# Reordering ACT's squares, one tile copy, the last rank matmuls and the first routing table in a fused attention + MoE + MoE kernel

## The edit

Layer 0's squares of a tile's y move from the end of the tile's own slot in ACT's program to the next tile's slot, behind its relus, its exponentials and the copy of the tile after it; the squares of the layer's last tile move behind layer 1's first relus. In layer 1 the copy of the third tile (index 2) goes ahead of the second tile's exponentials. PE's last rank matmuls and counts of layer 0 are put into layer 1's first second product behind its third step instead of its second. The table of layer 0 is computed at the end of each branch of DVE's `If` instead of behind it.

```diff
--- before.py
+++ after.py
@@ -200,6 +200,8 @@
         s_pool0 = sem("s_pool0")
         s_const = sem("s_const")
         s_iota = sem("s_iota")
+        s_tab_fast = sem("s_tab_fast")
+        s_tab_gen = sem("s_tab_gen")
         s_general = sem("s_general")
         s_small = sem("s_small")
         s_gw = sem("s_gw")
@@ -1080,9 +1082,9 @@
                     act.wait_ge(L.y, i + FIRST)
                     nc.scalar.activation(tmp_b[0:UNIT, :], banks[4][UNIT:P, :], ACT.Copy).then_inc(L.yt, 1)
 
-                def squares(i):
-                    act.wait_ge(L.y, i + (1 + FIRST))
-                    act.wait_ge(L.row, i + FIRST)
+                def squares_before(L, i):
+                    act.wait_ge(L.y, i + FIRST)
+                    act.wait_ge(L.row, i + (FIRST - 1))
                     nc.scalar.activation(y_sq, y_sb, ACT.Square, accum_out=y_norm[:, :]).then_inc(L.sq, 1)
 
                 if n == 0:
@@ -1096,21 +1098,23 @@
                     emb_squares(range(2, E))
                     nc.scalar.activation(emb_root, emb_ss, ACT.Sqrt).then_inc(s_emb_rt, 1)
                     fills(range(0, 1))
-                    squares(0)
                 else:
                     act.sem_inc(L.xt, 1)
                     relu_full(0)
+                    squares_before(layers[0], end)
                     act.wait_ge(x_tile[1], EARLY * TILE_DMAS)
                     x_copy(L, 1)
                     act.sem_inc(L.yt, 1)
                     fills(range(0, 1))
                     gate_exps(0, 0)
                 relu_full(1)
-                gate_exps(1, 1)
+                if n == 0:
+                    gate_exps(1, 1)
+                    squares_before(L, 1)
                 next_copy(2)
+                if n == 1:
+                    gate_exps(1, 1)
                 act.sem_inc(L.yt, 1)
-                if n == 0:
-                    squares(1)
                 fills(range(1, E // 2))
                 if n == 1:
                     next_weights(layers[0], E - 1 + BUFS, end)
@@ -1119,16 +1123,16 @@
                         relu_full(i)
                         gate_exps(i, e)
                         next_copy(i + 1)
+                        if n == 0:
+                            squares_before(L, i)
                         act.sem_inc(L.yt, 1)
-                        if n == 0:
-                            squares(i)
                     with act.Fori(mid, end) as i:
                         relu_half(i)
                         gate_exps(i, e)
                         next_copy(i + 1)
+                        if n == 0:
+                            squares_before(L, i)
                         high_sums(i)
-                        if n == 0:
-                            squares(i)
                     if n == 0 and e < E - 1 or n == 1 and e < E - BUFS:
                         next_weights(L, n * E + e + BUFS, end)
 
@@ -1308,7 +1312,7 @@
                 dve.wait_ge(L.xt, i + FIRST)
                 squares_turned(x_g).then_inc(L.t1, 1)
 
-            def tables(n, L):
+            def tables(n, L, link):
 
                 dve.wait_ge(L.counts, 1)
                 total, fill_to = banks[7][:, 0:E], tab_f[:, FILL_ROW, :]
@@ -1499,6 +1503,7 @@
             fast = dve.value_load(fast_i[0:1, 0:1], min_val=0, max_val=1)
             with dve.If(fast > 0):
                 attention_steps(dve, step, early_work)
+                tables(0, layers[0], Chain(dve, s_tab_fast))
             with dve.Else():
                 link_general = Chain(dve, s_general)
                 for h in range(H):
@@ -1509,10 +1514,12 @@
                 early_turn(0)
                 early_valid(0)
                 early_turn(1)
+                tables(0, layers[0], Chain(dve, s_tab_gen))
 
             slots0 = 0
             for n, L in enumerate(layers):
-                tables(n, L)
+                if n == 1:
+                    tables(n, L, link)
                 slots0 = experts(n, L, slots0)
 
 
@@ -1709,7 +1716,7 @@
                         rank_rows(layers[0], end)
                         counts([pre1[:, :], hot1[:, :]])
 
-                    second_full(L, 0, w2, last_ranks, 1)
+                    second_full(L, 0, w2, last_ranks, 2)
                 w1, w2 = weights_here(n * E + 1)
                 first_full(L, 1, w1)
                 mids, ends = {}, {}
```

## The program it belongs to

```python
def _moe_ref(x, w_gate, w_output_gate, w1, w2):          # x 3072 x 512, E = 8, w1 512 x 1024, w2 1024 x 512
    logits = x @ w_gate
    e_idx = np.argmax(logits, axis=1)
    ...
    for e in range(E):
        mask = e_idx == e
        h = np.maximum(x[mask] @ w1[e], 0.0)
        ye = h @ w2[e]
        out[mask] = gate_w[mask, None] * eom[mask, e, None] * ye
    return out

def _moe2_ref(x, expert_emb, tau, w1, w2):
    xn = x / (np.linalg.norm(x, axis=-1, keepdims=True) + 1e-06)
    en = expert_emb / (np.linalg.norm(expert_emb, axis=-1, keepdims=True) + 1e-06)
    logits = xn @ en.T / tau
    expert_idx = np.argmax(logits, axis=1)
    ...
```

## Baseline

| | us |
|---|---|
| median of three runs (lowest, highest) | 1032.52 (1030.95, 1033.49) |
| the profiled execution's own time | 1030.28 |
| its span | 1028.4 |
| PE busy | 983.0 (96%) |
| PE weight loads busy | 688.8 (67%) |
| DVE busy | 663.7 (65%) |
| ACT busy | 341.3 (33%) |
| Pool busy | 190.0 (18%) |
| granted TensorE clock, share of full | 0.993 |

### Its profile

One profiled execution on the slowest core, in us unless ns is written; L12 is line 12 of the kernel. 1 busy time (PEld: TensorE's weight loads), 2 busy tenths in 40 slices (PEclk: granted clock), 3 DMA queues, 4 the chain that ended last, 5 costly groups with the idle time before them and its releaser, 6 DMA issues.

```text
span 1028.4 us, 25270 instructions
## 1 busy us (share of the span) xinstructions
PE 983.0 (96%) x6666; PEld 688.8 (67%) x6666; DVE 663.7 (65%) x2707; ACT 341.3 (33%) x1087; POOL 190.0 (18%) x406
## 2 busy tenths in 40 slices
PE   4999999999999999999999998999999999999993
PEld 3788888877656757675767675665757665676771
DVE  6788888866887877688677768544454435435332
ACT  3877777744232222222222222012121212112111
POOL 1122222421122111122111132201110111111011
PEclk9999999999999999999999999999999999999997
DMA  9976658765133515151515150456524345211100
GB/s 175 228 177 149 154 144 229 276 246 148 43 112 118 188 43 189 42 187 44 190 40 195 42 201 23 88 194 209 186 82 160 95 137 189 55 32 40 37 20 14
DMA packets 148576, 131.65 MB, mean 128 GB/s; under 512 B 96204, under 2 KB 121100, under 8 KB 146320
## 3 DMA queue, kind: packets, MB, share of 16 engines
q1 hardware_dynamic: 123136, 51.42, 21.8%
q10 hardware_dynamic: 17376, 57.75, 15.3%
q0 software_dynamic: 7984, 21.56, 6.0%
HBM read 102.52 MB, written 26.92 MB: 126 GB/s over the span
## 4 chain that ended last, share of the span: by engine, by line
PE 50%; issue 24%; DMA 12%; POOL 5%; DVE 4%; POOLq 1%; ACT 1%; SPq 0%; ACTq 0%; DVEq 0%
PE bank L1634 13%; PE bank L1644 13%; DMA bins<-q_in,sidx 11%; PE bank L1528 7%; PE bank L1580 5%; PE bank L1619 4%; PE bank L1756 4%; PE bank L1732 3%; POOL q_in L878 3%; POOL pad_p L821 2%; PE bank L1546 1%; DMA bins<-x_tok,sc_i 1%; DMA gates_w<-n_moe_w_output_gate_dram 1%; PE bank L1740 0%; POOL x_g L657 0%
## 5 line engine op out<-in xcount | busy, mean ns | idle before, releaser
L1634 PEld LDWEIGHTS bank<-x_gt,w_sb 128*128 128x128 f32 x1856 | 210.3, 192 | 8.3 <-issue 8.2
L1634 PE MATMUL bank<-x_gt,w_sb 128*128 128x128 f32 x1856 | 214.3, 277 | 0.1
L1644 PE MATMUL bank<-w_sb,h_t 128*128 128x512 f32 x464 | 204.2, 593 | 0.1
L821 POOL TENSOR_TENSOR pad_p<-zeros 128x1 f32<-128x1 f32 x159 | 34.8, 219 | 764.5 <-DVE y_two L1424 229.6
L1644 PEld LDWEIGHTS bank<-w_sb,h_t 128*128 128x128 f32 x464 | 86.2, 191 | 97.1 <-issue 96.6
L1049 ACT ACTIVATE h_t<-bank 128x256 f32<-128x256 f32 x168 | 61.5, 383 | 248.2 <-PE bank L1634 238.2
L1288 DVE STREAM_TRANSPOSE x_st<-x_g 128x512 f32<-128x512 f32 x66 | 73.1, 1108 | 53.1 <-DMA pay<-bins 42.4
L1634 PEld LDWEIGHTS bank<-x_gt,kv 128*128 128x128 f32 x832 | 94.2, 192 | 5.2 <-issue 3.5
L1634 PE MATMUL bank<-x_gt,kv 128*128 128x128 f32 x832 | 95.9, 276 | 0.8 <-ACT x_gt L987 0.8
L1644 PE MATMUL bank<-kv,h_t 128*128 128x512 f32 x208 | 93.4, 602 | 0.0
L1086 ACT ACTIVATE y_two<-y_two 128x512 f32<-128x512 f32 x32 | 20.2, 631 | 189.6 <-DVE y_two L1424 149.7
(11 more groups left out here) (206 smaller groups left out, 1359.5 us busy)
## 6 DMA issues: line engine op xcount, KB each, us to landing
w_sb<-in_moe_w_dram ACTq DMA_DIRECT2D x18, 2048.0 KB, 11.3
kv<-in_moe_w_dram ACTq DMA_DIRECT2D x8, 2048.0 KB, 8.5
x_g<-bins SPq DMA_DIRECT2D x388, 32.0 KB
w_sb<-in_moe_w_dram SPq DMA_DIRECT2D x4, 2048.0 KB, 15.4
q_in<-in_q_dram SPq DMA_DIRECT2D x24, 256.0 KB, 3.8
kv<-in_k_dram SPq DMA_DIRECT2D x24, 256.0 KB, 4.5
kv<-in_v_dram SPq DMA_DIRECT2D x24, 256.0 KB, 3.4
kv<-in_moe_w_dram SPq DMA_DIRECT2D x2, 2048.0 KB, 13.4
```

Source lines behind the costliest of these rows:

```text
L821: return nc.gpsimd.tensor_tensor(pad_p[:, at:at + 1], zeros[:, 0:1], zeros[:, 0:1], ALU.add)
L1634: m_ = T.matmul(banks[k][:, f * P:(f + 1) * P], w1[:, c * FF + at:c * FF + at + P], x_gt[:, c, :], start=(c == 0), stop=(c == KC - 1))
L1644: m_ = T.matmul(banks[4][:, :], h_t[:, c, :], w2[:, c * DM:(c + 1) * DM], start=(c == 0), stop=(c == FC - 1))
```

## Expected

PE is busy for 96% of the span, so only its gaps were taken to count. 1032.5 - 1.1 (layer 1's start) - 0.2 (layer 0's half tiles) = 1031.2; predicted 1031.1 us, range 1028.7 to 1032.9.

## On the chip

Slower: a run takes 0.59% more time than it did.

| | before | after |
|---|---|---|
| median of six runs, us | 1032.12 (1030.95 to 1033.49) | 1038.72 (1035.43 to 1039.57) |
| ratio to before, with its 95% interval | | 1.0059 (1.0047 to 1.0070) |
| the profiled execution, us | 1030.28 | 1039.57 |
| mean granted TensorE clock | 0.993 (the profiled execution) | 0.985 to 0.989 (six runs) |

The change makes the kernel 6 us slower. Two lines of the page of the changed kernel: span, and busy time by engine (us, share of the span, instructions).

A forecast was written before the change was run, and what follows sets the result against it.

The forecast's parts named there:

- The exchange of waits: Layer 0's half tiles: PE's 2.2 us of waits at L1740 give way to waits for DVE's hot; 0.2 us gained.
- Layer 1's start: PE's gaps of 1.00 us before the last ranks and 0.76 us before the third tile: 1.65 us gained, net 1.1.
- the 0.6 us earlier that was assumed: Layer 1's start: ACT's fills and loop entry still wait for the exponentials and get only some 0.6 us earlier.
- The norm in full tiles: DVE gets its norm about 1.3 us later, inside the 4.08 us it idles before the ranks; no cost counted.
- The way to slower that the prediction named: Late norm delays DVE's transpose and the load, 0.2 us in some 20 full tiles: 1035 us; slower by over 0.3%: 0.07.
- The table ahead of the jump: Layer 0's start: table some 3.5 us earlier, first fill hardly moves, DVE's first slot 1.6 us later with slack; zero.

## Afterwards

### Why the prediction was wrong

The prediction was 1031.1 us (its sum gave 1031.2), within 0.3% of before; measured were 1038.72 us against 1032.12, a ratio of 1.0059 (1.0047 to 1.0070).

**The main cause.** The granted TensorE clock falls to its lower level, 1.2 of 2.4 GHz, for 3.4 us behind an idle piece of PE that the change made longer, and each fall costs 1.7 us. Where a half tile follows a half tile, PE used to stand twice, 0.77 us for ACT's relu and, 4.6 us later, 1.07 us for DVE's choice of experts. With the squares out of the way the relu is on time, and PE stands once, for 1.8 to 1.9 us. In the profiled executions this added stretches at half clock behind three such places, which cost 1.63 to 1.70 us each, and one behind a wait of 1.56 us at the layer's last half tile. The mean clock fell from 0.993 to 0.985 to 0.989 in all six runs; in 81 further runs of the kernel before it was 0.992 to 0.994.

These runs show it. The squares moved alone gave a ratio of 1.0049 (1.0031 to 1.0067); everything else without them 1.0004 (0.9995 to 1.0013). With late squares in full tiles only it was 1.0011, in half tiles only 1.0050. Four useless 128x128 matmuls ahead of the wait in every half tile of layer 0, which filled the long idle piece, brought the changed kernel from 1.0059 to 1.0029 and the clock back to 0.993; of what is left, some 2.4 us are matmuls added where PE had not waited. One more scoring operation of DVE in the kernel before, which made its wait 1.68 us with the squares untouched, gave the same stretches, a clock of 0.987 to 0.991 and a ratio of 1.0032.

**The step that failed.** The prediction began by saying that, with PE busy for 96% of the span, only its gaps count. Of the half tiles it said that PE would wait for DVE instead of for ACT, that DVE sets the pace there, and counted 0.2 us of gain. The exchange of waits was right: DVE's choices still came 10.7 us apart. What failed is that it counted PE's busy time as fixed and idle time as worth its length wherever it lies: the term for the clock was nothing, without a reason. Measured, PE's idle time grew by 1.7 us and its busy time, with the same 6666 instructions, by 7.6 us. The prediction never asked what one idle piece of 1.9 us does that two of 0.8 and 1.1 us do not, though a stretch at half clock already stood in the trace of before, at 642 us, 2.2 us behind the 1.0 us wait for layer 0's last rank matmuls. The Trainium skill, page "TensorE: Matmul & The Clock Gate", section "HAM oscillation — how this bites in real kernels", describes a kernel whose matmul bursts start at the lower clock after each wait for a DMA. This trace agrees in kind but not in size: the waits of that example are about 3 to 5 us, and here pieces of 1.6 to 1.9 us were often enough.

**Layer 1's start** was to give 1.65 us, by the earlier copy of the third tile and by rank matmuls put one step later, and to return 0.5 us. With these two alone the ratio was 0.9999 (0.9988 to 1.0010). Both gaps of PE went, but PE then waited 2.8 us for the third tile's first relu. ACT comes to it only some 7 us after the exponentials (662.31 to 669.44 us in the kernel before), behind three fills, a weight load and a loop entry, and the fills did not get the 0.6 us earlier that was assumed. The term was mis-sized. With the fills ahead of the copy as well, and that weight load issued later by another queue, PE ran through and the kernel took 1028.70 us, a ratio of 0.9965 (0.9954 to 0.9977).

**The norm in full tiles** came 1.3 us later, inside DVE's slack, which went from 4.08 to 2.78 us: right. The way to slower that the prediction named, this norm costing PE 0.2 us in each of some 20 full tiles, was not the one that occurred: late squares in full tiles only gave 1.0011 (0.9999 to 1.0023).

**The table ahead of the jump** (DVE's 5.16 us without work between the attention branch and the mixtures) was counted as zero. Alone it measured 1.0000 (0.9990 to 1.0010). DVE's first slot starts 2.3 us later against the matmuls rather than the 1.6 us predicted, and in the profile PE pays a part of it (1.31 instead of 0.30 us for the third tile's choice). An effect below 1 us stays open.

What is not settled: why the clock falls behind one idle piece and not behind another of the same length. With the late squares in half tiles only, five of seven runs had a mean clock of 0.987 to 0.990 and two of 0.993 and 0.995; the one trace, of the run at 0.995, has idle pieces of 1.89, 1.82 and 1.89 us in the three places and no stretch at half clock behind any. So a longer idle piece makes the fall likely here, and does not alone decide it.

### What to carry to other kernels

When a wait on a non-critical engine is removed, look at where the idle time of the bottleneck engine goes: in this kernel two short gaps of TensorE that became one of nearly 2 us were often followed by a lower clock, and the removal cost more than the wait did. Compare TensorE's busy time at equal instruction counts and the granted clock before looking for a wait. And an engine made free sooner issues its DMAs sooner: follow those to what they run beside, as the fills moved early cost 3 us until the weight load behind them was moved away from the tile loads. Last, count an added instruction in the trace: the matmuls meant for three places ran in eleven.

### What the runs showed of the hardware

- TensorE was granted half the clock for 3.4 us behind idle pieces of PE between long busy stretches, often but not always. In the fourteen traces, behind attention, it stood alone for 1.5 to 3 us at 27 places, and such a stretch began at 14 of them, from 0.5 us before to 1.2 us after the end of the piece; the shortest was 1.56 us, and the longest without one 2.81 us. Of 37 pieces of 0.8 to 1.5 us, 2 were followed by one.
- Two shorter pieces close together did it too: 0.93 and 1.13 us with 0.6 us of matmuls between them. Pieces of 0.77 and 1.07 us that lay 4.6 us apart did not.
- It varies from run to run: the same kernel took 1030.71 us without such a stretch in its layers and 1038.68 us at a mean clock of 0.987.
- The DMAs alone do not decide it: the clock fell with them at 29 GB/s and stayed up with them at 390 GB/s.
- Adding 1.16 us of matmuls into each long idle piece made a kernel about 3 us faster.
- 4 MB of weights issued 3.2 us earlier, among ten small row loads, delayed the rows by 6.7 us.
